# Chunk visits every three slots, and the last second-layer work of the first loop placed between the first seven-product groups

**Trace summary.** The page is one execution under the profiler, slowest core; times in us unless marked ns, Lnnn a source line. Parts: engine busy times, 40 slices in busy tenths (PEclk is TensorE's granted clock), DMA queues, the critical chain, the costliest instruction groups (busy, mean ns, idle before and its releaser), DMA issues. The chain is left out here.

```text
span 1364.4 us, 33124 instructions
## 1 busy us (share of the span) xinstructions
PE 1306.2 (96%) x12146; PEld 1054.4 (77%) x12146; DVE 958.7 (70%) x1842; ACT 611.8 (45%) x1335; POOL 1017.4 (75%) x1356
## 2 busy tenths in 40 slices
PE   7899999999999999999999889999999997699998
PEld 6778787877787787787777668888888886477877
DVE  7966777777777777777775766767676666676665
ACT  6543344433455443445555444343434343455542
POOL 8876776767767777777655998787878785888772
PEclk9999999999999999999999999999999999899999
DMA  5443334343333443333223210111101010010101
GB/s 164 116 142 111 120 107 119 121 119 118 106 111 108 142 123 119 100 111 105 95 87 103 70 70 26 68 34 55 50 26 70 25 47 24 0 47 24 47 1 69
DMA packets 61069, 112.55 MB, mean 82 GB/s; under 512 B 7152, under 2 KB 31984, under 8 KB 60912
## 3 DMA queue, kind: packets, MB, share of 16 engines
q1 hardware_dynamic: 60912, 110.45, 25.9%
HBM read 105.66 MB, written 4.77 MB: 81 GB/s over the span
## 5 line engine op out<-in xcount | busy, mean ns | idle before, releaser
L1761 POOL TENSOR_TENSOR w_lo<-w_raw,w_hi 128x384 fp32r<-128x384 f32 x288 | 291.3, 1032 | 189.0 <-ACT w_hi L1515 188.3
L1826 POOL TENSOR_TENSOR h_lo<-g,h_hi 128x512 fp32r<-128x512 f32 x144 | 185.2, 1294 | 96.7 <-ACT h_hi L1592 96.5
L1508 ACT ACTIVATE h_hi<-psum 128x512 fp32r<-128x512 f32 (+1 forms) x144 | 84.9, 589 | 324.2 <-DVE psum L1121 260.5
L1592 ACT ACTIVATE h_hi<-g 128x512 fp32r<-128x512 f32 x144 | 90.6, 634 | 238.7 <-PE psum L919 131.1
L919 PE MATMUL psum<-h_hi,w_hi 128*128 128x512 f32 x432 | 170.7, 395 | 13.0 <-DVE acc L1286 6.2
L872 PE MATMUL psum<-h_hi,w_hi 128*128 128x512 f32 x423 | 173.6, 410 | 1.8 <-DVE h_lo L1139 1.8
L853 PE MATMUL psum<-x_hi,w_hi 128*128 128x512 f32 (+1 forms) x432 | 167.2, 387 | 5.8 <-issue 5.0
L919 PE MATMUL psum<-h_lo,w_hi 128*128 128x512 f32 x432 | 169.3, 392 | 0.0
L919 PE MATMUL psum<-h_hi,w_lo 128*128 128x512 f32 x432 | 169.2, 392 | 0.0
L853 PE MATMUL psum<-x_lo,w_hi 128*128 128x512 f32 (+1 forms) x432 | 166.7, 386 | 0.0
L853 PE MATMUL psum<-x_hi,w_lo 128*128 128x512 f32 (+1 forms) x432 | 166.7, 386 | 0.0
(11 more groups left out here) (151 smaller groups left out, 2921.2 us busy)
## 6 DMA issues: line engine op xcount, KB each, us to landing
w_raw<-w SPq DMA_DIRECT2D x192, 384.0 KB, 3.1
alpha_q<-qa SPq DMA_DIRECT2D x48, 256.0 KB, 4.1
k_raw<-kk SPq DMA_DIRECT2D x48, 128.0 KB, 3.5
v_sb<-v SPq DMA_DIRECT2D x48, 96.0 KB, 2.9
probs<-prob_scratch SPq DMA_DIRECT2D x12, 256.0 KB, 3.9
probs<-prob_scratch SPq DMA_DIRECT2D x4, 768.0 KB, 4.0
out<-result SPq DMA_DIRECT2D x9, 256.0 KB, 3.5
out<-xa SPq DMA_DIRECT2D x9, 256.0 KB, 2.0
```

Source lines behind the costliest of these rows:

```text
L1508: act.activation(h_at(h_hi, x_hi, g)[:, cols], h_bank[g % 2][:, cols], ACT.Relu if g < PLAIN else ACT.Copy).then_inc(hh_made, 1)
L1592: act.activation(h2_hi[:, b % H_RING, :], g32[:, b % G_RING, :], ACT.Copy).then_inc(block_hi_made, 1)
L1761: op = pool.tensor_tensor(w_lo[:, g % RING, cols], w_raw[:, g % RAW, cols], w_hi[:, g % RING, cols].bitcast(F32), ALU.subtract)
L1826: pool.tensor_tensor(h2_lo[:, b % H_RING, :], g32[:, b % G_RING, :], hi, ALU.subtract).then_inc(block_lo_made, 1)
```

**Starting point.**

- median of 3 runs: 1366.68 us
- the profiled execution's own time: 1366.32 us
- its span: 1364.4 us
- TensorE busy over the span: 1306.2 us (96%)
- VectorE / ScalarE / GpSimd busy over the span: 70% / 45% / 75%
- from 300 to 400 us (in the loop): TensorE, VectorE, ScalarE, GpSimd busy: 99.13, 75.67, 44.44, 73.80 us
- from 740 to 820 us (end of the loop, first group), TensorE busy: 68.7 us of 80
- first matmul of the group products: 783.00 us

**Reference program.**

```
# attention with decaying state: 4 x 8 heads, 768 positions, head size 48
for t in range(768):
    state = alpha[t][:, None] * state + k[t][:, None] * v[t][None, :]
    y[t] = q[t] @ state
x = y as 3072 tokens x 384
# four experts, 384 -> 1024 -> 384
p = domain_probs / (domain_probs.sum(-1) + 1e-9)
x = sum(p[:, e:e+1] * (relu(x @ w1[e]) @ w2[e]) for e in range(4))
# gated layer, 384 -> 2048 -> 384
h = x @ w_in
out = (h * clip(h + 3, 0, 6) / 6) @ w_out
```

**Patch.** Five things are changed.

- Chunks 16 to 47 are visited every 3 slots; before it was every 3.25 (3, 3, 3, 4). The last score visit is in slot 123 instead of 130.
- The query steps of the next chunk begin in the slot of a score visit instead of the slot behind it, and both gatherings of query parts stand ahead of the weight split in ScalarE's list.
- The combinations of x and their splits are laid over the last 16 slots instead of the last 8, with none in the last three.
- `project(142)` comes after the third of the first 15 products, `project(143)` after the eighth. The copying of their result on VectorE (`collect`), and on ScalarE the second-layer split and the weight forms of group 1, come later in group 0.
- In the groups beside which units run, one accumulation (`accumulate(q - 1, 4)`) stands ahead of the last `finish_block`.

```diff
-Q_SHARE = {2: (4, 3), 3: (2, 3, 2), 4: (2, 2, 2, 1), 5: (0, 3, 1, 2, 1)}
+Q_SHARE = {3: (2, 3, 2), 4: (2, 2, 2, 1), 5: (1, 2, 2, 2, 0)}
...
-    return 30 + 13 * (n - 2 * PER_TILE) // 4
+    return 30 + 3 * (n - 2 * PER_TILE)
...
-        first = score_slot(n - lead) + 1
+        first = score_slot(n - lead) + after
...
-Q_AT = spread(Q_SHARE, 1, Q_EARLY)
-K_AT = spread(K_SHARE, 2, 0)
+Q_AT = spread(Q_SHARE, 1, Q_EARLY, 0)
+K_AT = spread(K_SHARE, 2, 0, 1)
...
-BUILD_FROM = SLOTS - 8
+BUILD_FROM = SLOTS - 16
... TensorE
-            for g in range(SLOTS - BEHIND, SLOTS):
-                project(g)
             for q in range(GROUPS + 1):
                 if q == 0:
                     for name, *_ in PRODUCTS:
                         product(q, name)
+                        if name == "P0":
+                            project(SLOTS - 2)
+                        if name == "P9":
+                            project(SLOTS - 1)
... VectorE
-                    for part in ((0,), (1,), (2,), (3, 4), (5, 6), (7,), (8,), ())[g - BUILD_FROM]:
+                    for part in ((0,), (), (1,), (), (2,), (3,), (4,), (5,), (6,), (), (7,), (8,), (), (), (), ())[
+                            g - BUILD_FROM]:
                         combinations(0, part)
             hidden_lo(SLOTS - 1)
-            collect(len(PHASES) - 1)
...
                     mix(q, 0, 2, 1, sums[2], sums[4], stage(q, 0), ALU.add)
+                    if q == 0:
+                        dve.wait_ge(hl_made, made(SLOTS - 1))
...
                     finish_block(q, 0)
+                    if q == 0:
+                        collect(len(PHASES) - 1)
...
                     mix(q, 4, 9, 4, stage(q, 1), sums[2], stage(q, 2), ALU.subtract)
+                    if q == 0:
+                        dve.wait_ge(out_free, K3 * len(PHASES))
...
                     finish_block(q, 4)
+                    if beside:
+                        accumulate(q - 1, 4)
                     finish_block(q, 5)
                     if beside:
-                        for n in range(4, NU):
+                        for n in range(5, NU):
                             accumulate(q - 1, n)
... ScalarE
                 if g + 1 in SCORE_AT:
-                    gather_q(SCORE_AT[g + 1], MERGED[0])
+                    for l in MERGED:
+                        gather_q(SCORE_AT[g + 1], l)
...
-                if g + 1 in SCORE_AT:
-                    gather_q(SCORE_AT[g + 1], MERGED[1])
...
+                elif q == 0:
+                    keep_sum(q, 0)
+                    keep_sum(q, 1)
...
                 if of_experts(q):
                     keep_sum(q, 3)
+                    if q == 0:
+                        second_hi(q)
+                        forms_hi(q + 1, 0)
+                        forms_hi(q + 1, 1)
                     for j in range(NB - 1):
                         block_hi(q, j)
```

More of the change, by code:

```diff
@@ L106, with spread @@
 STATE_AT = {state_slot(n): n for n in range(PER_TILE, CHUNKS)}
-def spread(share, lead, early):
+def spread(share, lead, early, after):
     at = {}
     for n in range(PER_TILE + lead, CHUNKS):
-        first = score_slot(n - lead) + 1
+        first = score_slot(n - lead) + after
         width = score_slot(n - lead + 1) - first
@@ L1641, in _ @@
                         decay_state(n)
-                if g + 1 in SCORE_AT:
-                    gather_q(SCORE_AT[g + 1], MERGED[1])
                 if g >= BUILD_FROM:
-                    for name in (("P4", "P0", "P2"), ("P13", "P11", "P14"), ("P3", "P7"), ("P1", "P8"), ("P5", "P12"),
-                                 ("P9",), ("P6", "P10"), ())[g - BUILD_FROM]:
+                    for name in (("P4", "P0", "P2"), (), ("P13", "P11", "P14"), ("P3",), ("P7",), ("P1",), ("P8",), (),
+                                 ("P5", "P12"), (), ("P9",), ("P6", "P10"), (), (), (), ())[g - BUILD_FROM]:
                         combined_hi(0, name)
@@ L1857, in _ @@
                 if g >= BUILD_FROM:
-                    for name in (("P2",), ("P11",), (), (), ("P1", "P8"), ("P5",), ("P12", "P9"), ("P6", "P10"))[
+                    for name in ((), ("P2",), (), ("P11",), (), (), ("P1",), ("P8",), (), ("P5",), ("P12",), ("P9",), ("P6",), ("P10",), (),
+                                 ())[
                             g - BUILD_FROM]:
```

**Outcome.** The kernel now needs 1.1% less time.

The changed kernel takes 1351.74 us (median of 4 runs, 1349.38 to 1353.37) where the kernel before took 1366.79 us (1365.48 to 1367.59). The ratio is 0.9889 with a 95% interval from 0.9872 to 0.9907, so it is 15 us faster. The execution of the changed kernel that was profiled took 1352.57 us, with a span of 1350.7 us. TensorE is busy for 1306.0 us of it, as before (1306.2 us).

The account below looks back on a forecast made before the run. TensorE was taken to bound the kernel, busy 1306.2 of 1364.4 us, so mainly idle time could be won. The sum 1366.7 - 6 (query parts) - 6 (loop end) + 1 (group 0) = 1355.7 became 1355 us, range 1347 to 1363.

Parts of the forecast that it names:

- The waits for the query parts: In the loop TensorE idles 12 times for 7.2 us on gathered query parts; most would go, winning 6 us.
- the seven query steps in two slots: In the loop, a chunk three slots behind the last had only two slots for them; three now, part of 6 us.
- The end of the loop: TensorE's 3.45 us idle behind two x combinations, 1.7 us of slower matmuls and 1.36 us wait nearly all go: 6 us.
- The two second-layer steps between the first products: Products ahead of both steps help win the loop end's 6 us; group 0 gains nothing and 1 us is lost.
- the copies: In group 0 the collecting now stands inside the mix chain; given no size of its own, 1 us lost in all.
- GpSimd's late run: Its 7.9 us run begins only after project(143); group 1's first product may wait 1 to 4 us; 1 us counted lost.
- The accumulation: The accumulation moved in the later groups was counted as nothing.
- The denser spacing: In the loop, 31 periods each make TensorE wait 0.6 us, 18.6 us, giving about 1373 us; slower had chance 0.05.

**Why the prediction was right in its sum and wrong in three of its terms.**

The forecast was 1355 us (1347 to 1363); 1351.74 us were measured. The main cause of the gain is the order of one engine's list in the loop: ScalarE split weights for a later slot (0.84 us) between two gatherings of query parts that TensorE was about to read. With that order alone changed the kernel took 1357.9 us, and with the query steps begun a slot earlier as well 1356.8 us, 9.9 us less than before. That is two thirds of the 15 us.

- *The waits for the query parts, forecast as 6 us.* Right mechanism, wrong size: 9.9 us. TensorE's row of waits says 7.2 us, 12 times. But the delay of a score visit, read from matmul start to matmul start, is above 0.40 us in 26 of 40 cases, and against the undisturbed 0.32 us they sum to 10.1 us. A matmul's end as the profile has it lies 0.16 us behind the start of the next, so that the first part of every wait is hidden under it and short waits do not show as waits at all. Leaving a margin below 7.2 us was the wrong direction. The reason that was put first, the seven query steps in two slots, was also the smaller one: the order of ScalarE's list alone was worth 8.9 us of the 9.9.
- *The end of the loop, forecast as 6 us for combinations and placement together.* The combinations' part held in the main: with them back in the last 8 slots the kernel took 4.7 us more, and the idle 3.45 us returned as 3.49 us, with 0.43 us from matmul to matmul behind it instead of 0.23 us. "Nearly all of that goes" was too much, though: spread over 16 slots they bring a new wait of 1.34 us in the loop.
- *The two second-layer steps between the first products, forecast as part of those 6 us, less 1 us.* This step failed. With the old order put back, both steps ahead of the first product, the changed kernel took 1347.0 us, 4.7 us less. The waits of 1.36 and 0.42 us ahead of these steps were gone with the earlier combinations alone, so there was nothing left to fill. But that is not the whole of it: with the combinations late too, the new order takes 3.8 us more up to the first product of group 2 (53.6 against 49.7 us). What the steps themselves had filled, GpSimd's low weight forms, was uncovered: 1.77 us ahead of the first product. Two more waits grew, beside the copies in the mix chain and the late weight split, to 2.12 and 2.69 us. The granted clock fell twice behind them, and the slower matmuls make up 3.0 us of the stretch. The forecast named two of these costs (the copies and GpSimd's late run), put the second at the first product of group 1, where 0.3 us were lost, and priced them far too low. It left out the clock here, though it had counted it at the end of the loop, and did not ask what the moved work had been hiding.
- *The accumulation, forecast as nothing.* It was worth 3.5 us: with it alone put back the kernel took 1355.2 us. The seven waits of 0.33 us stood in the trace of before. With it put back each of the last six groups takes 23.1 us, and 22.5 us in the changed kernel.
- *The denser spacing, named as the strongest danger.* Alone it made the kernel 3 us slower (1369.7 us), through the same late gatherings. With the gatherings early and the combinations in the last 8 slots, the loop took 694.9 us with chunks every 3 slots and 694.5 us with every 3.25: VectorE and the others had room. The danger was real in kind and went with the order of the gatherings.

The parts sum to 9.9 + 4.7 + 3.5 - 4.7 = 13.4 us, against 15.05 us; each is uncertain by about 2.5 us, and some were measured on the kernel before and some on the changed one. That the sum came near is partly luck. For the end of the loop and group 0 the forecast had 5 us, and the parts measured there, 4.7 us won and 4.7 us lost, come to nothing. What it missed upward (3.9 us of the query parts, 3.5 us of the accumulation) outweighed this.

**What to carry to other kernels.**

In a list worked in order, look at what stands just ahead of an instruction that the limiting engine waits for; work for a later slot there can cost up to its length at each pass (here a split of 0.84 us cost 8.9 us over 40 visits), and moving it was free here. Before moving work away from a place, ask what was running behind it: the two second-layer steps hid GpSimd's forms, and moving them to fill a gap of 1.36 us opened one of 1.77 us, lengthened two more and brought slower matmuls behind them. Take the price of a short repeated wait from starts of the waiting engine's instructions, at a disturbed and an undisturbed pass, and not from its idle time.

**What the runs showed of the hardware.**

- A combination of two SBUF operands on VectorE has no fixed price. In the kernel before, the twelve of them took between 677 and 2220 ns:

```profile
L1188 DVE TENSOR_TENSOR xa<-xa x12: 677/927/2220, 740.7 to 775.1; 128x512 f32<-128x512 f32 x12
```

Two of them, ahead of the longest idle stretch of TensorE at the end of the loop, took 3.42 us from 766.66 us on, while GpSimd worked on two low parts from 766.58 us for 2.94 us. The Trainium skill, "SBUF — State Buffer", section "SBUF: two separate sides", says that a VectorE operation with two SBUF inputs and a GpSimd operation that reads SBUF lock each other out for a whole instruction. The trace agrees: VectorE's operations with one operand in PSUM stayed at 0.68 to 0.70 us beside a busy GpSimd, and combinations that ran while GpSimd was idle, as at 754.99 us, took 0.68 us. No run took GpSimd's work away.

- The granted clock of TensorE fell in the changed kernel behind idle stretches of 2.12 and 2.69 us, to means of 0.67 (780 to 785 us) and 0.70 (790 to 795 us), with 0.43 us from matmul to matmul, the rate of the 1.2 GHz level, instead of 0.23 us. Eight and seven matmuls were slow, which cost 1.6 and 1.4 us. With the old order of group 0 (the two second-layer steps ahead of the products), 1.62 and 1.64 us of idle time at the same places left it at 1.00. The length of the idle stretch does not decide alone: in that same kernel 2.70 us, later on, left the clock at 1.00 as well (the mean of 1173 to 1178 us):

```profile
1172.31 0.47 PE L919 MATMUL psum<-h_hi,w_hi 128*128 128x512 f32 x1 [2.70 <-POOL h_lo L1828]
```
